# Weighing four pairs per tile in one block, and the low part of the gate after the next scores

### Which function is being tuned?

```python
scores = q @ k.T / 8 - slope * dist          # kept where 0 <= i - j < n_local, or j < n_global
a = softmax(scores)
x = a @ v                                    # heads side by side: 1536 x 512
for w_in, w_out, s, b in (layer1, layer2):   # layer2 has s = 1, b = 0
    r = relu(x @ w_in)
    x = (s * r * r + b) @ w_out
```

### What does the change do?

Three things are done. The values of a tile's four pairs are weighed together in the first step of the next tile, into all of `ps_b`, and the whole tile is split at once; the transposed probabilities of pairs 2 and 3 are kept in the upper half of `values`, and the loads of values are moved behind the weighing that frees their buffers. `apply_gate` becomes `gate_hi` and `gate_lo`, and in the steps with attention `gate_lo` of a step runs in the next step, after that step's scores on VectorE. ScalarE does one exponential of a single column behind its first DMA issues, which brings its table load there.

```diff
-            pending = new and j % 2 == 0 or (attention and u == L2 - 1 and is_first(g) and j == 0)
+            pending = (new or attention and u == L2 - 1 and is_first(g)) and j == 0
 ...
         def out_of_head(bank, j, h):
-            return bank[h * D:(h + 1) * D, (j % 2) * P:(j % 2 + 1) * P]
+            return bank[h * D:(h + 1) * D, j * P:(j + 1) * P]
+        def turned(j):
+            return probs_t[:, j] if j < 2 else flat(values[:, HP:], (j - 2) * 4 * P, 4 * P)
 ...
                 if pending:
                     pe.wait_ge(pt_copied, n)
-                    for ago in (2, 1):
-                        c = (j - ago) % HP
 ...
-                            weigh_scaled(c, ps_b, values[:, c])
+                    for c in range(HP):
+                        pe.wait_ge(v_loaded[c], 16 * (tile - LEAD))
+                        weigh_scaled(c, ps_b, values[:, c])
                 def turn():
                     if new:
-                        if j % 2:
+                        if j or is_first(g) and u == 0:
                             pe.wait_ge(pt_copied, n)
                         else:
-                            pe.wait_ge(xp_lo_done, couples(tile, j))
+                            pe.wait_ge(xp_lo_done, tile - LEAD)
 ...
+            act.wait_ge(zeros_ready, 1)
+            nc.scalar.activation(table_load[:], zeros[:, 0:1], ACT.Exp)
 ...
-            def split_couple_hi(n, tile, j, bank):
+            def split_tile_hi(n, tile, bank):
                 act.wait_ge(pv_ready, n)
-                nc.scalar.copy(couple_part(x_hi, tile, j), couple_out(bank)).then_inc(xp_hi_done, 1)
+                nc.scalar.copy(xt_part(x_hi, tile), tile_out(bank)).then_inc(xp_hi_done, 1)
 ...
+            def gate_left(u, g, j):
+                if not isinstance(u, int) or u >= L2 - 1 or is_last_pair(u, g, j):
+                    return ()
+                return (gate_hi, gate_lo) if is_first(g) and j == 0 else (gate_lo,)
 ...
+                def gate_of_last():
+                    for part_of_gate in gate_left(u, g, j - 1) if j else (gate_lo,):
+                        part_of_gate(s - 1, (j - 1) % 2)
+                if new and boundary:
+                    gate_of_last()
                 if new:
                     negated_scores(n, j, (ps_s[:, 0:WIN], ps_s[:, WIN:]))
-                if new and u and is_first(g) and j == 1:
-                    apply_gate(s - 1, 0, size)
+                if new and not boundary:
+                    gate_of_last()
                 if pending:
-                    split_couple_lo(tile, j, ps_b)
+                    split_tile_lo(tile - 1, ps_b)
 ...
-                if not (new and boundary):
-                    apply_gate(s, j, size)
+                left = gate_left(u, g, j) if attention else ()
+                for part_of_gate in (gate_hi, gate_lo):
+                    if part_of_gate not in left:
+                        part_of_gate(s, j % 2)
```

More of the change, by code:

```diff
@@ L93, in block_mixed_stack @@
         rowsum = sb("rowsum", [P, 1])
+        table_load = sb("table_load", [P, 1])
         recip = sb("recip", [P, 2])
@@ L364, in out_of_head, with tile_out @@
         def out_of_head(bank, j, h):
-            return bank[h * D:(h + 1) * D, (j % 2) * P:(j % 2 + 1) * P]
[L367 to L374, removed]
+            return bank[h * D:(h + 1) * D, j * P:(j + 1) * P]
+        def tile_out(bank):
+            return bank.rearrange("p (k n) -> p k n", n=P)
+        def turned(j):
+            return probs_t[:, j] if j < 2 else flat(values[:, HP:], (j - 2) * 4 * P, 4 * P)
         PLACES = 2 * HP
@@ L418, in _, with load_values @@
         def _(sp):
-            def load_values(n, j, after_lead):
-                wait(sp, pv_ready, n - 2 * HP + 1 if after_lead else n - 3)
+            def load_values(n, j):
+                wait(sp, pv_ready, n - 2 * HP + 1 if isinstance(n, int) and n < LED + HP else n - 3)
                 sp.dma_start(values[:, j], v_in[bass.ds(n, 1)].rearrange("o p n -> (o p) n")).then_inc(v_loaded[j], 16)
@@ L435, in load_led_values @@
                 sp.dma_start(led_values(n)[:, 0:columns], v_in[n, :, 0:columns]
-                             ).then_inc(led_v_loaded[place(n)], 16)
+                             ).then_inc(v_loaded[0] if n == LED else led_v_loaded[place(n)], 16)
             def load_pair(n, j, before_split):
@@ L448, in load_pair @@
                                  ).then_inc(qk_loaded[j], 16)
-                load_values(n, j, before_split and n < LED + HP)
             def load_weights(layer, g, j):
@@ L473, in _ @@
                     load_pair(n, n % 4, True)
+                    load_values(n, n % 4)
                     load_weights(0, 0, n - LED - 1)
@@ L483, in _ @@
                 for j in range(4):
+                    load_values(LED + HP + j, j)
+                for j in range(4):
                     load_pair(LED + 2 * HP + j, j, False)
@@ L487, in _ @@
                     for j in range(4):
+                        load_values(HP * (tile - 1) + j, j)
+                    for j in range(4):
                         load_pair(HP * tile + j, j, False)
+                for j in range(4):
+                    load_values(HP * (NT - 1) + j, j)
             with sp.Else():
@@ L579, in weigh_scaled @@
                         last = nc.tensor.matmul(out_of_head(bank, j, h), v[:, first:first + D],
-                                                probs_t[:, j % 2, (2 * seg + h) * P:(2 * seg + h + 1) * P],
+                                                turned(j)[:, (2 * seg + h) * P:(2 * seg + h + 1) * P],
                                                 start=(seg == 0), stop=(seg == 1))
@@ L626, in up @@
                     if attention:
-                        pe.wait_ge(xp_hi_done, HP * NG * u // 2)
+                        pe.wait_ge(xp_hi_done, NG * u)
                     else:
@@ L637, in up @@
                     if attention:
-                        pe.wait_ge(xp_lo_done, HP * NG * u // 2)
+                        pe.wait_ge(xp_lo_done, NG * u)
                     else:
@@ L941, in exponentials, with copy_turned @@
                                          ACT.Exp, bias=nmax[:, j % 2, h:h + 1], scale=-1.0).then_inc(probs_ready, 1)
+            def copy_turned(n, j, bank):
+                act.wait_ge(pt_ready, n + 1)
+                act.wait_ge(pv_ready, max(n - HP + 1, LED) if isinstance(n, int) else n - HP + 1)
+                nc.scalar.copy(turned(j), bank).then_inc(pt_copied, 1)
             def copy_pt(n, j, bank, columns=4 * P):
@@ L1010, in step @@
                 if pending:
-                    split_couple_hi(n, tile, j, ps_b)
+                    split_tile_hi(n, tile - 1, ps_b)
                 if new:
@@ L1025, in step @@
                     if new:
-                        copy_pt(n, j, ps_b)
+                        copy_turned(n, j, ps_b)
                 act.wait_ge(h_ready, s + 1)
@@ L1205, in scale_probs, with split_tile_lo @@
                                             inverse[:, h:h + 1], None, ALU.mult).then_inc(probs_scaled, 1)
[L1207 to L1210, removed]
+            def split_tile_lo(tile, bank):
+                dve.wait_ge(xp_hi_done, tile - LEAD + 1)
+                nc.vector.tensor_tensor(xt_part(x_lo, tile), tile_out(bank), xt_part(x_hi, tile), ALU.subtract
+                                        ).then_inc(xp_lo_done, 1)
             def split_xt_lo(tile, bank):
@@ L1441, in prepare, with gate_hi, gate_lo @@
                     sum_weights(1, 2, range(4))
-            def apply_gate(s, j, size):
-                s_gate, b_gate = gate[:, 0:1], gate[:, 1:2]
-                squares = square[:, j % 2, 0:size]
+            s_gate, b_gate = gate[:, 0:1], gate[:, 1:2]
+            def gate_hi(s, j):
                 dve.wait_ge(square_done, s + 1)
                 wait(dve, down_done, KC * (s - 1))
-                nc.vector.tensor_scalar(g_hi[:, j % 2, 0:size], squares, s_gate, b_gate, ALU.mult, ALU.add
+                nc.vector.tensor_scalar(g_hi[:, j], square[:, j], s_gate, b_gate, ALU.mult, ALU.add
                                         ).then_inc(g_hi_done, 1)
+            def gate_lo(s, j):
+                dve.wait_ge(square_done, s + 1)
+                wait(dve, down_done, KC * (s - 1))
                 wait(dve, g_lo_done, s)
-                nc.vector.tensor_scalar(g_f32[:, 0:size], squares, s_gate, b_gate, ALU.mult, ALU.add
+                nc.vector.tensor_scalar(g_f32[:], square[:, j], s_gate, b_gate, ALU.mult, ALU.add
                                         ).then_inc(g_f32_done, 1)
                 dve.wait_ge(g_f32_done, s + 1)
-                nc.vector.tensor_tensor(g_lo[:, j % 2, 0:size], g_f32[:, 0:size], g_hi[:, j % 2, 0:size], ALU.subtract
-                                        ).then_inc(g_lo_done, 1)
+                dve.wait_ge(g_hi_done, s + 1)
+                nc.vector.tensor_tensor(g_lo[:, j], g_f32[:], g_hi[:, j], ALU.subtract).then_inc(g_lo_done, 1)
```

(13 more changed lines are left out.)

### What did one profiled run look like?

How to read it: one execution, slowest core, us unless ns; L and a number is a source line. 1 busy time by engine, 2 the same in 40 slices (tenths; PEclk the granted TensorE clock), 3 DMA queues, 4 the chain that set the end, 5 groups by cost and what they waited for, 6 DMA issues and landing times.

```text
span 605.8 us, 11647 instructions
## 1 busy us (share of the span) xinstructions
PE 597.3 (99%) x3485; PEld 511.3 (84%) x3485; DVE 438.0 (72%) x944; ACT 380.1 (63%) x776; POOL 290.6 (48%) x223
## 2 busy tenths in 40 slices
PE   8999999999999999999999999999999999999997
PEld 5878888888788888888888899999898989999895
DVE  7867778888888877765754677667876678876664
ACT  5766666666666666554455468565776666765663
POOL 5246555556565556544654344525343342535341
PEclk9999999999999999999999999999999999999999
DMA  6767755332322221023223300000010000100001
GB/s 180 224 176 240 179 142 140 81 89 75 94 81 72 70 70 45 0 72 108 95 86 99 104 1 2 0 1 1 1 71 1 0 2 1 70 1 1 0 0 69
DMA packets 21134, 41.51 MB, mean 69 GB/s; under 512 B 3040, under 2 KB 11488, under 8 KB 21088
## 3 DMA queue, kind: packets, MB, share of 16 engines
q1 hardware_dynamic: 20512, 40.75, 23.7%
q10 hardware_dynamic: 576, 0.20, 0.1%
HBM read 37.80 MB, written 3.15 MB: 68 GB/s over the span
## 4 chain that ended last, share of the span: by engine, by line
PE 96%; DVE 2%; issue 1%; ACT 1%; DMA 0%; DVEq 0%; ACTq 0%
PE ps_y L670 14%; PE ps_y L662 14%; PE ps_y L664 14%; PE ps_h L634 7%; PE ps_h L642 7%; PE ps_h L647 7%; PE ps_h L872 4%; PE ps_h L871 4%; PE ps_h L870 4%; PE ps_b L579 3%; PE ps_b L570 2%; PE ps_s L872 2%; PE ps_s L871 2%; PE ps_s L870 2%; PE ps_y L606 1%; PE ps_b L590 1%
## 5 line engine op out<-in xcount | busy, mean ns | idle before, releaser
L662 PE MATMUL ps_y<-g_hi,wout_hi 128*128 128x512 f32 x384 | 150.1, 391 | 0.1
L664 PE MATMUL ps_y<-g_hi,wout_lo 128*128 128x512 f32 x384 | 149.9, 390 | 0.0
L670 PE MATMUL ps_y<-g_lo,wout_hi 128*128 128x512 f32 x384 | 106.1, 397 | 0.0
L1449 DVE TENSOR_SCALAR g_hi<-square,gate 128x512 fp32r<-128x512 f32 x48 | 50.5, 1053 | 63.1 <-ACT square L1034 63.1
L1617 POOL TENSOR_TENSOR k_lo<-qk_raw,qk_hi 128x512 fp32r<-128x512 f32 x31 | 45.9, 1482 | 89.7 <-DVE qk_hi L1159 89.7
L1635 POOL TENSOR_TENSOR wout_lo<-w_raw,wout_hi 128x512 fp32r<-128x512 f32 x48 | 64.5, 1343 | 46.2 <-ACT wout_hi L1008 46.2
L662 PEld LDWEIGHTS ps_y<-g_hi,wout_hi 128*128 128x128 f32 x384 | 72.2, 188 | 15.4 <-issue 0.8
L664 PEld LDWEIGHTS ps_y<-g_hi,wout_lo 128*128 128x128 f32 x384 | 72.2, 188 | 14.3
L670 PEld LDWEIGHTS ps_y<-g_lo,wout_hi 128*128 128x128 f32 x384 | 69.9, 188 | 12.8
L1629 POOL TENSOR_TENSOR win_parts<-w_raw,win_parts 128x512 fp32r<-128x512 f32 x48 | 66.1, 1377 | 14.5 <-ACT win_parts L907 12.3
L1088 ACT ACTIVATE relu<-h_sums 128x512 f32<-128x512 f32 x48 | 30.4, 633 | 59.7 <-DVE h_sums L1514 57.5
(11 more groups left out here) (180 smaller groups left out, 1466.2 us busy)
## 6 DMA issues: line engine op xcount, KB each, us to landing
w_raw<-w_in SPq DMA_DIRECT2D x32, 512.0 KB, 4.1
qk_raw<-qk_in SPq DMA_DIRECT2D x62, 192.0 KB, 3.3
values<-v_in SPq DMA_DIRECT2D x40, 132.0 KB, 2.7
out<-staged SPq DMA_DIRECT2D x12, 256.0 KB, 2.2
qk_raw<-lead_in SPq DMA_DIRECT2D x5, 192.0 KB, 2.6
w_raw<-lead_in SPq DMA_DIRECT2D x4, 192.0 KB, 3.4
qk_raw<-lead_in SPq DMA_DIRECT2D x4, 128.0 KB, 2.6
w_raw<-lead_in SPq DMA_DIRECT2D x4, 128.0 KB, 2.7
```

The lines of the kernel that those rows point to most:

```text
L662: nc.tensor.matmul(ps_y[:, k, 0:n], wout_hi[:, j % 2, k * P:(k + 1) * P], g, start=bank_read is not None, stop=False)
L664: nc.tensor.matmul(ps_y[:, k, 0:n], wout_lo[:, j % 2, k * P:(k + 1) * P], g, start=False, stop=False)
L670: nc.tensor.matmul(ps_y[:, k, 0:n], wout_hi[:, j % 2, k * P:(k + 1) * P], g_lo[:, j % 2, 0:n], start=False, stop=stop).then_inc(down_done, 1)
L1449: nc.vector.tensor_scalar(g_hi[:, j % 2, 0:size], squares, s_gate, b_gate, ALU.mult, ALU.add).then_inc(g_hi_done, 1)
```

### How fast was the old version?

| what | before |
|---|---|
| median of 3 runs | 607.84 us |
| the profiled execution: time, span | 607.55 us, 605.8 us |
| busy TensorE, VectorE, ScalarE, GpSimd | 597.3, 438.0, 380.1, 290.6 us |
| TensorE busy between 60 and 550 us | 489.8 of 490 us |
| share of TensorE in the chain that ended last | 96% |
| granted TensorE clock | 1.00 in every slice |
| `g_f32` and `g_lo` of a step on VectorE, medians | 0.54 and 0.69 us |

### What was predicted before the run?

TensorE was taken to bound the kernel from 60 to 550 us. From 607.84 us, 3.2 for merged blocks and 0.1 for the table load were subtracted, giving 604.5; the forecast was 604.6 us, between 603.4 and 606.4.

### Did it help?

New time over old: 0.9902, so faster.

The changed kernel takes 601.88 us (median of 4 runs, 601.60 to 602.81) against 607.86 us, 0.9902 of the time before with a 95% interval of 0.9889 to 0.9915: 5.98 us less, nearly twice the 3.3 us that the prediction summed up, and below its range.

The account below looks back on a forecast made before the run.

Parts of the forecast that it names:

- The weighing blocks: Weighing on TensorE: 8 blocks instead of 16 save 8 passages in and out of a block, 0.40 us each, 3.2 us.
- The gate's new place: Gate's low part between scores and scaling on VectorE: scaling ends about 0.25 us later, still ahead of the transposes; no cost.
- The table load: ScalarE's start: a load of 1.28 us leaves its path, worth 0 to 0.5 us, counted as 0.1 us.
- the step that failed most: TensorE, 60 to 550 us: practically always busy, so only less work or dead time on it shortens the stretch.
- The way to slower: Gate's operations run against GpSimd's, 0.8 us longer; TensorE waits 0.3 us in 24 steps: 611.7 us; chance of slower 0.07.

### Why was the prediction wrong?

The change makes the kernel 5.98 us faster, and it has three causes. About 3.0 us come from merging the weighing blocks, given the new order of the gate; 1.15 us from that order, which ends a wait of TensorE in the first step with a pair; and 1.8 us from a new column of 4 bytes per partition, which moved the buffers behind it by 32 bytes of SBUF, after which TensorE ran the same matmuls faster. The prediction had the first and put the other two at nothing. Of these the third was the larger: with every other buffer back at its old address the changed kernel took 603.69 us, within the forecast of 603.4 to 606.4, and as it stood 601.88.

**The weighing blocks, right in mechanism and size.** The prediction took 0.40 us for entering and leaving a block, saved 8 times: 3.2 us. A block of four pairs adds 2.11 us to its step where two blocks of two added 2.54, so 0.43 us are saved per tile. With its other buffers at the old addresses the changed kernel takes 603.69 us, the kernel before with the new order alone 606.72: 3.03 us (the first has the early table load too, which moved no start). The cost does lie at the block's two ends: 0.37 us beyond the records' own pace around a block of two pairs, 0.36 around a block of four. The records name weight tiles of 128*64 in the block and of 128*128 around it. The Trainium skill, on the page "TensorEngine Tiling (Array Packing)", section "Key Properties", states that a change of tiling mode drains TensorE; the trace agrees that passing into the block and out of it costs these 0.36 to 0.37 us, but no run here separates a drain from other causes.

**What that gain rests on was not seen.** The prediction booked 3.2 us for the merging by itself. With the merging alone, the gate in its old place, the kernel took 607.04 us, 0.83 us less than before: VectorE took a step's scores only behind the whole gate of the step before, and TensorE now waited for the scaled probabilities in the later steps of a tile (3.8 us in 10 waits of its weight loads, of a kind that the trace of before does not have). The second block had been giving VectorE 1.27 us in the middle of each tile; without it VectorE took the scores 1.33, 1.69 and 2.08 us late in three steps in a row. Merging and new order together save 4.18 us, 2.2 us more than the 0.83 and 1.15 us that each has alone.

**The gate's new place: a term put at nothing.** The prediction asked only whether the move of the gate's low part makes TensorE wait, found slack, and counted zero. The slack was rightly seen though too large: the scaling came 0.48 us later in its step, not 0.25, and kept 0.25 us. But the move also ended a wait that was in the trace already, 1.41 us before the transposes of the first step with a pair. There VectorE stood idle for a square that the gate's high part needed, while scores lay ready; and in that step the change moves the whole gate behind the scores, which the prediction, speaking of the low part alone, did not read from the diff. With the gate's order changed alone the kernel took 606.72 us, 1.15 us less, and the wait was 0.29 us. The prediction's words that TensorE is busy "between 60 and 550 us" left out this step, at 39 to 47 us.

**The table load, right that it matters little.** The prediction gave it 0.1 us; the load moved from 5.26 to 2.61 us, and the first step with a pair began at 39.40 in place of 39.39 us, so it saved nothing there. The Trainium skill, on the page "ScalarE: Activation LUTs", section "What ACT_TABLE_LOAD costs", gives about 1283 ns for a load; the trace agrees with 1.28 us.

**The 4 bytes beside it: the step that failed most.** The prediction began with the rule that, as TensorE is busy all the time, "only less work or dead time on TensorE itself" can shorten that stretch, from 60 to 550 us, so the second layer, with the same matmuls before and after, got no term. But the column that the early exponential writes moves all later buffers of SBUF by 32 bytes, and TensorE then ran the same work faster without having idled before. An unused column of 4 bytes, alone, took the kernel before from 607.87 to 605.92 us; allocating the column last in the changed kernel brought 601.88 back to 603.69 us. Most of it, 1.5 us, lies in the second layer, where products of 256 columns started every 120.0 ns and now start every 117.8 ns in half of the streams and every 119.0 in the other half. Why the addresses matter stays open.

**The way to slower did not come.** The prediction's rival had the gate's operations slowed in front of the scaling, with 0.3 us of waiting in each of the 24 steps with a pair and no block. In the changed kernel TensorE waits for the scaling twice, 0.5 us in all, against twice and 1.6 us before.

### What carries over to other kernels?

Before an operation on a helping engine is called neutral because it has slack in the steady state, go through the waits of the bounding engine in all the steps that it touches, first and last ones too, and ask which of them it ends; and ask of every stretch that a change takes off the bounding engine whose slack it was. A change that adds a buffer, however small, moves those behind it: to tell its idea from its layout, time the old kernel with the buffer unused, or the new one with the buffer allocated last. A stream on an engine that reads as fully busy can still run at two paces, so compare starts over many instructions, not the busy share.

### What did the runs show of the hardware?

TensorE's pace in a stream of matmuls depended on where buffers lie in SBUF. Products of 256 columns started every 120.0 ns at the old addresses, and every 117.8 and 119.0 ns, in alternate streams, with the later buffers moved by 32 bytes. TensorE was counted busy for 240.00 of the 240 us between 350 and 590 us and its clock granted in full (1.00) in both. A move by 64 bytes gave 117.8 to 118.0 and 119.0 ns; moving only the sums and what lies behind them gave 118.5. Which buffers must lie where was not found, nor whether it is TensorE's own operands or those of the other engines that count.

A block of products with weight tiles of 128*64 among products with 128*128 cost TensorE 0.36 to 0.37 us beyond the records' own pace, at its two ends, once per block: 0.37 with 16 records, 0.36 with 32. What in the passage takes the time was not separated.
